# Attention's v in two scaled fp16 pieces in place of three bf16 pieces, in one kernel of attention and two dense stages

### What does this kernel compute?

```python
q_assign = np.argmax(np.einsum('bhsd,hcd->bhsc', q_n, c_n), axis=-1)    # 16 centroids a head
k_assign = np.argmax(np.einsum('bhsd,hcd->bhsc', k_n, c_n), axis=-1)
mask = q_assign[:, :, :, None] == k_assign[:, :, None, :]
scores = scale * np.matmul(q, k.transpose(0, 1, 3, 2))
scores = np.where(mask, scores, -1000000000.0)
scores = scores - np.max(scores, axis=-1, keepdims=True)
attn = np.exp(scores)
attn = attn / (np.sum(attn, axis=-1, keepdims=True) + 1e-09)
out = np.matmul(attn, v).astype(np.float32)
...
x = _moe_ref(x=x, **moe_kwargs)
return _moe2_ref(x=x, **moe2_kwargs)
```

### Which lines change?

v goes into two fp16 pieces of 64 columns in place of three bf16 pieces. For each head GpSimd first folds the positive and negative parts of v to 24 values a partition (`top_v`), TensorE multiplies them with a constant matrix (`unit`), and VectorE takes their maximum, keeps its exponent bits and inverts them, one power of two per head. GpSimd scales v by it before the cut, and scales the reciprocals of the softmax sums by its inverse. The p_hi product then has 128 columns, the p_lo product 64 (it reads the high piece of v alone), and the copy of their sum out of PSUM 128. The one-hots of q and k come from one VectorE operation; the complement of k's is made in ScalarE's copy of the mask, as 1 - x. The semaphore counts follow.

```diff
--- before.py
+++ after.py
@@ -157,6 +157,11 @@
     LAG = 2
     PB = 4
     PX = 3
+    VS = 4
+    SHRINK, ROOM = 2.0 ** -11, 2.0 ** -3
+    LEAST = 2.0 ** -80
+    HALVINGS = 5
+    TOPS = 2 * S * D // P >> HALVINGS
     AWAKE = (17, 5, 18, 40)
     SCALE = float(D) ** -0.5
     FF, DM = a["w_in"].shape[1], a["w_out"].shape[1]
...
@@ -286,7 +297,7 @@
             def load_v(h):
                 s = h % 2
                 if h >= 2:
-                    sp.wait_ge(v_step, V_STEP * (h - 2) + 2)
+                    sp.wait_ge(v_step, V_STEP * (h - 1))
                 sp.dma_start(v_raw[s][:, :, :], v_rows[h]).then_inc(v_in[s], 16)
 
             def move_hi(h):
@@ -375,33 +386,45 @@
                 pool.wait_ge(hi_cut, h + 1)
                 Gp.tensor_tensor(qk_lo[:, :], qk[s][:, :], qk_hi[:, :], ALU.subtract).then_inc(lo_cut, 1)
 
+            def top_v(h):
+                s = h % 2
+                raw = v_raw[s][:, :, :].rearrange("p t d -> p (t d)")
+                n = T * D // 2
+                pool.wait_ge(v_in[s], 16 * (h // 2 + 1))
+                if h >= 1:
+                    pool.wait_ge(unit_full, h)
+                Gp.tensor_scalar(v_top[:, 0:2 * n], raw, LEAST, SHRINK, ALU.max, ALU.mult)
+                Gp.tensor_scalar(v_top[:, 2 * n:4 * n], raw, 0.0, -SHRINK, ALU.min, ALU.mult).then_inc(v_topped, 1)
+                n *= 2
+                for i in range(1, HALVINGS + 1):
+                    pool.wait_ge(v_topped, (HALVINGS + 1) * h + i)
+                    Gp.tensor_tensor(v_top[:, 0:n], v_top[:, 0:n], v_top[:, n:2 * n], ALU.add).then_inc(v_topped, 1)
+                    n //= 2
+
             def cut_v(h):
                 s = h % 2
-                k = V_STEP * h
-                lo, hi, mid = (v_cut[s][:, :, D * i:D * (i + 1)] for i in range(3))
-                pool.wait_ge(v_in[s], 16 * (h // 2 + 1))
+                hi, lo = (v_cut[s][:, :, D * i:D * (i + 1)] for i in range(2))
+                scale = v_scale[:, h % VS:h % VS + 1]
+                pool.wait_ge(unit_step, 3 * (h + 1))
                 if h >= 2:
                     pool.wait_ge(pv_full, T * (h - 1))
+                Gp.tensor_scalar(v_raw[s][:, :, :], v_raw[s][:, :, :], scale, None, ALU.mult).then_inc(v_step, 1)
+                pool.wait_ge(v_step, V_STEP * h + 1)
                 Gp.tensor_copy(hi, v_raw[s][:, :, :]).then_inc(v_step, 1)
-                pool.wait_ge(v_step, k + 1)
-                Gp.tensor_tensor(v_rest[:, :, :], v_raw[s][:, :, :], hi, ALU.subtract).then_inc(v_step, 1)
-                pool.wait_ge(v_step, k + 2)
-                Gp.tensor_copy(mid, v_rest[:, :, :]).then_inc(v_step, 1)
-                pool.wait_ge(v_step, k + 3)
-                Gp.tensor_tensor(lo, v_rest[:, :, :], mid, ALU.subtract).then_inc(v_step, 1)
-                pool.wait_ge(v_step, k + 4)
+                pool.wait_ge(v_step, V_STEP * h + 2)
+                Gp.tensor_tensor(lo, v_raw[s][:, :, :], hi, ALU.subtract).then_inc(v_step, 1)
 
             def normalise(h):
                 s = h % 2
                 n = h // 2
                 mine = x_rows[n % 2][:, :, s * D:(s + 1) * D]
-                part = [pv_sb[s][:, :, D * i:D * (i + 1)] for i in range(3)]
+                part = [pv_sb[s][:, :, D * i:D * (i + 1)] for i in range(2)]
                 pool.wait_ge(pv_out, T * (h + 1))
                 pool.wait_ge(inverse, 2 * h + 2)
-                Gp.tensor_tensor(part[0], part[0], part[2], ALU.add).then_inc(norm_step, 1)
+                Gp.tensor_scalar(recip[s][:, :], recip[s][:, :], v_unit[:, h % VS:h % VS + 1], None,
+                                 ALU.mult)
+                Gp.tensor_tensor(part[0], part[0], part[1], ALU.add).then_inc(norm_step, 1)
                 pool.wait_ge(norm_step, NORM * h + 1)
-                Gp.tensor_tensor(part[0], part[0], part[1], ALU.add).then_inc(norm_step, 1)
-                pool.wait_ge(norm_step, NORM * h + 2)
                 if n >= 2 and s == 0:
                     pool.wait_ge(xt_full, 2 * (n - 1))
                 Gp.tensor_tensor(mine, part[0], recip[s][:, :].unsqueeze(2).to_broadcast([P, T, D]),
@@ -427,16 +450,20 @@
                                  ALU.subtract).then_inc(dense_step, 1)
 
             Gp.memset(one_hot[:, :, :, :], 0.0).then_inc(one_hot_set, 1)
+            Gp.memset(v_mean[:, :], ROOM).then_inc(mean_set, 1)
             cut_low(0)
             scale_q(1)
+            top_v(0)
             cut_low(1)
-            cut_v(0)
             Gp.memset(empty_row[:, :], 0.0).then_inc(empty_set, 1)
             pool.wait_ge(empty_set, 1)
             Gp.iota(empty_row[:, DM:DM + 1].bitcast(I32), pattern=[[0, 1]], base=NO_TOKEN,
                     channel_multiplier=0).then_inc(empty_set, 1)
             scale_q(2)
+            cut_v(0)
             for h in range(HEADS):
+                if h + 1 < HEADS:
+                    top_v(h + 1)
                 if h + 2 < HEADS:
                     cut_low(h + 2)
                 if h >= 1:
@@ -473,7 +500,8 @@
                 act.wait_ge(oht_full, h + 1)
                 if h >= 1:
                     act.wait_ge(mask_moved[(h - 1) % 2], 32 * ((h - 1) // 2 + 1))
-                copy(mask_rows[:, :], misc16[0:64, 0:S], scale=mask_scale[:, 0:1]).then_inc(mask_out, 1)
+                nc.scalar.activation(mask_rows[:, :], misc16[0:64, 0:S], ACT.Identity, scale=mask_scale[:, 0:1],
+                                     bias=mask_scale[:, 1:2]).then_inc(mask_out, 1)
 
             def exps(g):
                 h, t = divmod(g, T)
...
@@ -549,10 +577,24 @@
         def _(dve):
             V = nc.vector
 
+            def unit(h):
+                i = h % VS
+                dve.wait_ge(unit_full, h + 1)
+                if h >= VS:
+                    dve.wait_ge(norm_step, NORM * (h - VS + 1))
+                V.tensor_reduce(v_most[:, :], unit_ps, AX.X, ALU.max).then_inc(unit_step, 1)
+                dve.wait_ge(unit_step, 3 * h + 1)
+                V.tensor_scalar(v_unit[:, i:i + 1].bitcast(I32), v_most[:, :].bitcast(I32), 0x7F800000, None,
+                                ALU.bitwise_and).then_inc(unit_step, 1)
+                dve.wait_ge(unit_step, 3 * h + 2)
+                V.reciprocal(v_scale[:, i:i + 1], v_unit[:, i:i + 1]).then_inc(unit_step, 1)
+
             def tops(h):
                 k = PICK * h
                 lg = misc[:, 0:2 * T * C].rearrange("p (g c) -> p g c", c=C)
                 dve.wait_ge(lg_full, h + 1)
+                if h >= 1:
+                    unit(h - 1)
                 V.tensor_reduce(lg_max[:, :], lg, AX.X, ALU.max).then_inc(pick, 1)
                 dve.wait_ge(pick, k + 1)
                 V.tensor_tensor(lg_eq[:, :, :], lg, lg_max[:, :].unsqueeze(2).to_broadcast([P, 2 * T, C]),
@@ -573,11 +615,9 @@
                     dve.wait_ge(oht_full, h)
                 else:
                     dve.wait_ge(one_hot_set, 1)
-                mine = lg_eq[:, :, :].rearrange("p (t s) c -> p t s c", s=2)
-                best = lg_rank[:, :].rearrange("p (t s) -> p t s", s=2)
-                for s, op in enumerate((ALU.is_equal, ALU.not_equal)):
-                    V.tensor_tensor(one_hot[:, :, s, 0:C], mine[:, :, s, :],
-                                    best[:, :, s].unsqueeze(2).to_broadcast([P, T, C]), op).then_inc(pick, 1)
+                mine = one_hot[:, :, :, 0:C].rearrange("p t s c -> p (t s) c")
+                V.tensor_tensor(mine, lg_eq[:, :, :], lg_rank[:, :].unsqueeze(2).to_broadcast([P, 2 * T, C]),
+                                ALU.is_equal).then_inc(pick, 1)
 
             def clusters(h):
                 tops(h)
...
@@ -656,6 +698,8 @@
                             firsts(h + 2)
                         if t == 4:
                             marks(h + 2)
+                    if h == HEADS - 2 and t == 2:
+                        unit(HEADS - 1)
                     if t == T - 1:
                         invert(h)
             start.top(dve, 0, 0)
@@ -667,6 +711,10 @@
         @block.tensor
         def _(pe):
             mm = nc.tensor.matmul
+
+            def unit(h):
+                pe.wait_ge(v_topped, (HALVINGS + 1) * (h + 1))
+                mm(unit_ps, v_mean[:, :], v_top[:, 0:TOPS], start=True, stop=True).then_inc(unit_full, 1)
 
             def logits(h, first=0, last=T):
                 s = h % 2
@@ -723,10 +773,10 @@
                     pe.wait_ge(pv_out, g)
 
                 def high(kt):
-                    return mm(pv_ps[:, 0:3 * D], p_hi[g % PB][:, kt, :], vc[:, kt, :], start=kt == 0, stop=kt == T - 1)
+                    return mm(pv_ps[:, 0:2 * D], p_hi[g % PB][:, kt, :], vc[:, kt, :], start=kt == 0, stop=kt == T - 1)
 
                 def low(kt):
-                    return mm(pv_ps[:, D:3 * D], p_lo[g % PB][:, kt, :], vc[:, kt, D:3 * D], start=False, stop=False)
+                    return mm(pv_ps[:, D:2 * D], p_lo[g % PB][:, kt, :], vc[:, kt, 0:D], start=False, stop=False)
 
                 for kt in range(T - 1):
```

(31 more changed lines are left out.)

### What did one profiled run look like?

One profiled execution on the slowest core, in us unless ns is written; L12 is line 12 of the kernel. 1 busy time (PEld: TensorE's weight loads), 2 busy tenths in 40 slices (PEclk: granted clock), 3 DMA queues, 4 the chain that ended last, 5 costly groups with the idle time before them and its releaser, 6 DMA issues. The chain is left out here.

```text
span 660.4 us, 13116 instructions
## 1 busy us (share of the span) xinstructions
PE 622.7 (94%) x4591; PEld 557.6 (84%) x4591; DVE 445.8 (68%) x890; ACT 372.8 (56%) x778; POOL 276.9 (42%) x242
## 2 busy tenths in 40 slices
PE   6999999999999999989999999863999999999994
PEld 4899999999999999868778888753998989988993
DVE  4688888888888898477777657731655626656620
ACT  2688888888888899423323342221555535555530
POOL 4547776777878777547343111011022010120111
PEclk9799999999999999999999999995999999999998
DMA  6677676767576740066000000005886456766400
GB/s 155 182 183 196 165 197 153 207 159 185 154 190 161 193 98 1 1 210 236 17 16 32 16 16 17 33 32 190 307 268 217 148 196 204 248 223 211 145 22 13
DMA packets 45062, 92.45 MB, mean 140 GB/s; under 512 B 10558, under 2 KB 12734, under 8 KB 44992
## 3 DMA queue, kind: packets, MB, share of 16 engines
q1 hardware_dynamic: 42112, 85.21, 44.2%
q0 software_dynamic: 2880, 6.31, 2.6%
HBM read 53.71 MB, written 18.91 MB: 110 GB/s over the span
## 5 line engine op out<-in xcount | busy, mean ns | idle before, releaser
L594 DVE TENSOR_TENSOR p_lo<-lnt_ps,p_hi 128x384 f16<-128x384 f32 x192 | 103.9, 549 | 21.6 <-ACT p_hi L461 20.0
L461 ACT ACTIVATE p_hi<-lnt_ps 128x384 f16<-128x384 f32 x192 | 91.7, 489 | 34.5 <-PE lnt_ps L713 33.5
L589 DVE TENSOR_REDUCE neg_max<-h_ps 128x1 f32<-128x768 f32 x96 | 91.3, 951 | 18.8 <-PE h_ps L702 18.7
L1314 POOL DMA_INDIRECT out<-x_t,info x24 | 26.7, 1111 | 176.8 <-ACT x_t L1323 132.0
L726 PE MATMUL one_ps<-v_cut,p_hi 128*128 128x192 bf16 x576 | 95.4, 246 | 0.7 <-ACT pv_sb L461 0.7
L702 PE MATMUL h_ps<-KK,QQ 128*128 128x384 f32 x384 | 92.1, 363 | 2.3 <-DMA KK<-mask_rows 2.3
L713 PE MATMUL lnt_ps<-consts,p_exp 128*128 128x128 f32 x576 | 92.1, 280 | 1.2 <-DVE p_lo L594 0.2
L485 ACT ACTIVATE p_exp<-h_ps,neg_max 128x768 f32<-128x768 f32 x96 | 86.6, 902 | 5.4 <-DVE neg_max L589 5.4
L729 PE MATMUL one_ps<-v_cut,p_lo 128*128 128x128 bf16 x576 | 79.5, 219 | 0.0
L713 PEld LDWEIGHTS lnt_ps<-consts,p_exp 128*128 128x128 f32 x576 | 69.2, 147 | 11.2 <-issue 3.7
L702 PEld LDWEIGHTS h_ps<-KK,QQ 128*128 128x128 f32 x384 | 63.5, 192 | 2.4 <-issue 2.4
(11 more groups left out here) (209 smaller groups left out, 1580.5 us busy)
## 6 DMA issues: line engine op xcount, KB each, us to landing
w_raw<-in_w SPq DMA_DIRECT2D x40, 512.0 KB, 4.9
x_t<-in_w SPq DMA_DIRECT2D x24, 512.0 KB, 4.6
x_sorted<-empty_row SPq DMA_DIRECT2D x24, 257.0 KB, 5.6
QQ<-qk_hi SPq DMA_DIRECT2D x32, 192.0 KB, 3.2
KK<-qk_hi SPq DMA_DIRECT2D x32, 192.0 KB, 3.9
x_t<-x_sorted SPq DMA_DIRECT2D x24, 256.0 KB, 4.7
qk<-in_qT SPq DMA_DIRECT2D x16, 192.0 KB, 4.5
qk<-in_kT SPq DMA_DIRECT2D x16, 192.0 KB, 4.6
```

What stands on the lines that cost most here:

```text
L461: return nc.scalar.activation(out, in_, ACT.Copy, **kw)
L589: V.tensor_reduce(neg_max[:, g % PB:g % PB + 1], both(s_ps[g % 2]), AX.XY, ALU.max, negate=True).then_inc(max_done, 1)
L594: V.tensor_tensor(p_lo[g % PB][:, TH * i:TH * (i + 1), :], t_ps[i][:, 0:HALF].rearrange("p (k q) -> p k q", q=P), p_hi[g % PB][:, TH * i:T ...
L1314: nc.gpsimd.indirect_dma_start(a["out"], bass.IndirectOffsetOnAxis(ap=info[:, g, 0:1].bitcast(U32), axis=0), y[b][:, :], None, bounds_chec ...
```

### How fast was the old version?

| what | before |
|---|---|
| device time, median of 3 (lowest to highest) | 660.6 us (660.54 to 662.52) |
| profiled execution: its own time, span | 662.17 us, 660.4 us |
| busy: TensorE / VectorE / ScalarE / GpSimd | 622.7 / 445.8 / 372.8 / 276.9 us |
| 96 exponentials, first to last start (the attention stage) | 19.3 to 267.1 us |
| P·V products by p_hi (192 columns) / by p_lo (128), 576 each | 95.4 / 79.5 us busy |
| v_raw load, issue to landing, least / median / most | 2.5 / 2.6 / 4.6 us |

### What happened to the run time?

Run time went up by 15.5%.

The changed kernel takes 763.98 us (median of 4, 762.7 to 764.89) against 661.07 us for the kernel before in the same runs: a ratio of 1.1551, 95% interval 1.1524 to 1.1578, so 15.5% slower. Its profiled execution spans 762.7 us with a mean granted clock of 0.915. The exponentials now run from 19.2 to 370.6 us; before, from 19.3 to 267.1. So the attention stage grew by 103.6 us, a head (six of the 95 intervals) from 15.7 to 22.2 us, and nothing behind it changed.

The account below looks back on a forecast made before the run. TensorE bounds the attention stage, but would wait in step 2 of each head on a loop through v's late load and GpSimd's fold: 660.6 + 28 + 6 − 3 = 691.6, taken as 690 us, range 669 to 704.

Parts of the forecast that it names:

- The loop: Attention stage, each head: product, three steps, mask copy, load of v, fold, signals; 17.7 us a head, 28 us for 14 heads.
- three steps up to the one-hot turn: TensorE's steps from the product over the next head's v to turning the one-hots: 8.1 us, 7.5 with narrower products.
- The fold is about 4.6 us: GpSimd's fold of v per head: about 1.2 us for a 384-element tensor_scalar, adds from 0.92 to 0.06, bubbles near 0.07.
- the possibility that out of place they would be twice as fast: GpSimd's tensor_scalar in the fold: out of place about twice as fast as in place, making the fold 3.4 us.
- The first product's stall: TensorE's wait for head 1's fold, ending near 34.6 us where TensorE would be there at 28: adds about 6.
- Issue and landing: Load of v behind the mask copy, from issue to arrival: 4.3 us of each head's loop.
- GpSimd has 16 to 18 us of work a head: GpSimd in the attention stage, with fold, wider scaling and dense pieces: 16 to 18 us a head, little slack left.
- 0.12 to 0.25 us: TensorE's narrower P·V products: saving per 2.6 us step, 12 to 24 us over 96 steps, not reaching the end.
- The strongest way to the other side: Fold of 3.4 us, other engines' queued work soaks up the remaining wait, narrower products win: 652 us; chance of faster 0.09.

### Why was the prediction wrong: right direction and mechanism, under a third of the size?

The forecast was 690 us, 669 to 704; the measured time is 763.98 us, 103 us above the kernel before instead of 29. That the kernel would be slower, and by which loop, was right. The loop was put at 17.7 us a head and measured 22.5 in the mean; over 14 heads that is 67 of the 74 us missed. The failed step is the length of the three steps between TensorE's product for the scale and its turn of the one-hots, 7.5 us in the forecast and 10.7 in the mean of the run, 3.2 of those 4.8 us; the fold of v is 1.3, the rest of the loop 0.3.

**The main cause.** In each head TensorE waits for a product over the next head's v; that v is loaded behind the mask rows of the same head, and GpSimd has to fold it first. This is a loop through all engines, and its length, not TensorE's work, sets the head: 22.2 us in the mean of the whole stage (22.5 in the 14 heads of the loop) against 15.7. TensorE stood 72.7 us in the run waiting for the fold. With the load of v alone moved ahead of the mask rows the changed kernel took 700.5 us, 63 less; with the search for the scale left out and one fixed power of two in its place, 679.2 us, 85 less.

**The term that failed most: "three steps up to the one-hot turn (8.1 us, 7.5 with narrower products)".** It took 10.7 us in the mean of 14 heads. The forecast took it from a TensorE that never stops. Two things lengthen it, and they don't add up. The first is the clock: TensorE stood 4.42 us up to 150.1 us, and from 150 to 155 us it was granted 0.50 of its clock (the level of 1.2 GHz), from 155 on 1.00. The second is that VectorE's one-hots, which TensorE turns, are held up by GpSimd: 2.46 us in the head at 150 us instead of 0.35. There the turn came 11.6 us after the product. At full clock, in a run in which 60 idle products stood before each wait, a head of the same kind still needed 11.5, because the one-hots then lasted 4.18 us, to the end of the same GpSimd subtraction. Where GpSimd had a cast in place of that subtraction, the turn came after 10.2 us at the lower clock and after 8.1 at the full one. With GpSimd made to wait for the one-hots, the way took 9.6 us in the mean at a clock that still fell after each stop. So of the 3.2 us some 1.1 are the collision, some 1.5 the clock, and 0.6 the gain of the narrower products, which doesn't show in steps behind a stop. This division is an estimate: it compares means over 14 heads, 10.7 and 9.6 us, with two single heads of 8.1.

**The missing cost: GpSimd holds up VectorE.** VectorE's one-hot operation reads both inputs from SBUF and needs 0.35 us; it lasted up to 3.32 us in the changed kernel and 4.40 with the fixed scale. The long ones all end 0.2 us behind one GpSimd operation, the subtraction for a piece of the dense weights, in every other head. It is not enough that GpSimd's operations follow each other without a gap: one-hots that began inside scale_q (GpSimd's scaling of q, a tensor_scalar) with a cast or a tensor_scalar next took 0.35 to 1.04 us. In the kernel before, GpSimd reached that work later: the one-hots (from 130.31 us) began ahead of scale_q (131.23); in the changed kernel they began (159.14) just behind the subtraction that follows it (159.01), and with the fixed scale (120.09) just behind scale_q (119.83). With GpSimd made to wait for the one-hots before scale_q, the changed kernel took 747.9 us instead of 764, and the one with a fixed scale 646.5 instead of 679.2. The kernel before had nothing of it to lose: the same wait there left it at 661.7 us. So the collision cost about 16 us in the changed kernel.

**"The fold is about 4.6 us."** It took 5.9. Each of the two tensor_scalar operations took 1.50 us for 384 elements where 1.2 was scaled from another shape with one operation; the possibility that out of place they would be twice as fast fell too. The five adds took 2.48 us, 2.79 with the gaps between them, where 1.8 was summed per element, since a short one doesn't shrink with its length: 233 ns for 24 elements. The first product's stall was 8.05 us where about 6 was put.

**Issue and landing, "4.3"** measured 4.3 us in the mean (1.3 and 3.1): right. The lines it was read from, 133.01 to 134.87 us and 2.6 more, give 4.5.

**"GpSimd has 16 to 18 us of work a head"** held as well: with the load moved ahead, a head took 18.4 us in the mean and GpSimd was busy 70.7 of 80 us.

**"0.12 to 0.25 us" a step for the narrower products** was read from the mean lengths of single products, 246 and 219 ns. These overlap; what counts is from start to start. Pairs of products start 85 ns apart in place of 137, 0.31 us a step for TensorE, 30 us in 96 steps. The gain at the end, without the search and the collision, was 15 us (661.7 to 646.5), about half of it. TensorE is then busy 153.1 of 160 us (159.3 before) and ScalarE 148.7 (140.7 before), so it may be that others begin to share the limit; no run shows it.

The strongest way to the other side (652 us) needed the queued work of the other engines to soak up the wait. They did the reverse: behind the stop at 150 us ScalarE and VectorE had run dry as well, idle for 4.97 and 5.09 us.

The whole difference can be walked edit by edit: 661.7 before with the single one-hot operation and GpSimd's wait; two-piece cut with a fixed scale −15.2, to 646.5; scale found by VectorE's maximum, with v loaded early, +7.3, to 653.8; load behind the mask rows +39.5, to 693.3; fold on GpSimd in place of VectorE's maximum +54.6, to 747.9; without GpSimd's wait +16.1, to 764.0. The sizes hold in this order only: with the early load the fold on GpSimd costs 53.9 us (653.8 to 707.7), but there the wait costs 7 where it saves 16 here.

What the lower clock costs in all was tested only in part: with TensorE kept busy by 60 idle products before each wait the changed kernel took 757.4 us, 7 less, with intervals that touch, but its clock in the stage rose only from 0.86 to 0.93. Of the heads in that run, those at full clock were 0.1 to 0.6 us shorter from product to product than their like at 0.50, because the one-hots or the load ended the wait in place of TensorE. The single one-hot operation was innocent: put alone into the kernel before it took 660.9 us.

### What carries over to other kernels?

A small result that the busiest engine must wait for is priced by the age of its input: write down when the input lands and what its load is queued behind, close the loop, and price the steps after a stop from a trace with stops, not from steady ones: the three steps here took 10.7 us where steady ones took 8.1. An engine with a quarter of its time idle, as GpSimd had in the stage before (busy 59.9 of 80 us), isn't free help: ask what its new operations will stand beside. Here the cheap form was one VectorE reduction of 0.54 us, v loaded almost a head earlier, and one wait that keeps GpSimd off the one-hots: 653.8 us, 1.2% better than before, where the change as made lost 15.5%. The same wait cost 7 us where GpSimd itself was full.

### What did the runs show of the hardware that was not expected?

- A VectorE operation with two SBUF inputs, 0.35 us long, lasted 4.40 us beside two GpSimd operations of 2.13 and 2.33 us, a tensor_scalar and a subtraction of two SBUF inputs, and 4.17 us beside 2.12 and 2.33 in the kernel with v loaded earlier. In the latter the GpSimd operation that came next took 1.60 us instead of 1.50. With a cast in place of the subtraction, as close behind the same tensor_scalar, it took 1.03 us, and with another tensor_scalar 0.77. VectorE's p_lo operations, with one PSUM input, stayed at 0.52 to 0.56 us all along. One wait that keeps both GpSimd operations off the one-hots was worth 33 us in the kernel with a fixed scale.
- The hold-up ended with the subtraction, not after a time of its own: the one-hots lasted 2.46 us when TensorE's slower clock brought them late, and 4.18 us when they came early, and the turn came after 11.6 and 11.5 us.
- After a stop of 4.42 us TensorE was granted 0.50 of its clock for about 5 us, and was busy for 9.7 us where the same steps at full clock took 7.6.
- GpSimd's time isn't proportional to elements: adds of 384, 192, 96, 48 and 24 elements a partition took 990, 587, 385, 283 and 233 ns.
- A P·V product of 64 columns with a 128 x 128 fp16 weight load of its own, paired with one of 128, kept an 85 ns pitch for the pair, near the bare column count at 2.4 GHz (80 ns, worked out from 192 columns). Pairs of 192 and 128 columns kept 137 ns, where the count gives 133.
